# An attention and two-expert-layer kernel: work of the opening stretch moved from VectorE to GpSimd and ScalarE, and unread TensorE products in two stands

## The diff under test

- The two clears of SC (1024 columns each) go from VectorE to the head of GpSimd's list.
- The six tabulations of the second unit go from VectorE, where they stood between the levels, to GpSimd, in one piece ahead of its first scaling of the second unit's keys. The first unit's queries are spread ahead of its first tabulation.
- `carry_own(1)`, four copies of the second unit's states, goes from VectorE to ScalarE.
- GpSimd's `split_low(0)` and `split_low(1)` come behind `join(1)`, which waits for the keys of both units in place of these splits; in `prepare(2)` GpSimd waits for the second unit's carried states ahead of `spread_distant`. VectorE's `split_low(3)` comes ahead of `low_x`.
- TensorE multiplies the 128x128 identity by itself 8 times between `deltas(1)` and `attend(0, 0)`, and 6 times between `diagonal(2)` and block 0. Nothing reads these products.

```diff
--- before.py
+++ after.py
@@ -693,6 +693,11 @@
                                                 start=True, stop=True)
                 last.then_inc(filled[own(u)], 1)
 
+            def keep_clock(out, n):
+
+                for i in range(n):
+                    nc.tensor.matmul(out[:, 0:P], ident[:, :], ident[:, :], start=True, stop=True)
+
             def attention(u, step):
                 if step == 0:
                     diagonal(u)
@@ -810,11 +815,14 @@
             turn(1, 1)
             deltas(0)
             deltas(1)
+            keep_clock(bank[7], 8)
             attend(0, 0)
             attend(0, 1)
             attend(1, 0)
             attend(1, 1)
             diagonal(AHEAD)
+            pe.wait_ge(stated[1], stated_at(1, states_in(1)))
+            keep_clock(bank[4], 6)
             for m in range(NTB):
                 for s in range(SLOTS1):
                     first(m, s)
@@ -1006,6 +1014,7 @@
             join(0)
             carry_own(0)
             carry_last(1)
+            carry_own(1)
             high_x(0)
             high_x(1)
             move_first()
@@ -1152,14 +1161,6 @@
                         nc.vector.scalar_tensor_tensor(state_slot(u, c + 1)[0:112, at], state_slot(u, c)[0:112, at], t,
                                                        src, op0=ALU.mult, op1=ALU.add).then_inc(stated[own(u)], 1)
 
-            def carry_own(u):
-                dve.wait_ge(v_in[own(u)], 16 * (turn_of(u) + 1))
-                dve.wait_ge(stated[own(u)], stated_at(u, UC - 1))
-                for hh in range(2):
-                    for odd in range(2):
-                        nc.vector.tensor_copy(carried_to(u, hh, odd)[:, :, 1:UC, :],
-                                              states_of(u, hh, odd)).then_inc(carried[own(u)], 1)
-
             def lay(u, n):
                 dve.wait_ge(filled[own(u)], filled_at(u, 14 + n))
                 src = fill_bank(u, 14 + n)[:, :].rearrange("p (m d) -> p m d", d=P)
@@ -1250,8 +1251,8 @@
                 nc.vector.tensor_tensor(HL[:, h_slot(g)], GG[:, h_slot(g)], HH[:, h_slot(g)].bitcast(fp32),
                                         ALU.subtract).then_inc(g_low, 1)
 
-            def paired_tabulate(u, first=0, last=NL):
-                for level in range(first, last):
+            def paired_tabulate(u):
+                for level in range(NL):
                     one, two, both = paired_tables(u, level)
                     if level:
                         dve.wait_ge(tabled[own(u)], level)
@@ -1301,11 +1302,8 @@
             nc.vector.memset(small[:, 2:3], 0.0)
             probabilities()
             dve.wait_ge(a_in[0], 16)
-            paired_tabulate(0, 0, 1)
             spread_queries(0)
-            paired_tabulate(0, 1)
-            for u in range(AHEAD):
-                nc.vector.memset(SC[u][:, :], 0.0).then_inc(zeroed, 1)
+            paired_tabulate(0)
             dve.wait_ge(zeroed, AHEAD)
             dve.wait_ge(masks_in, 16)
             pick_diagonal(0, 0)
@@ -1313,14 +1311,12 @@
             paired_rotate(0, 0)
             dve.wait_ge(a_in[1], 16)
             spread_queries(1)
-            paired_tabulate(1, 0, 1)
             pick_diagonal(1, 0)
             pick_diagonal(1, 1)
             paired_rotate(1, 0)
             paired_pick(0, 0)
             for level in range(1, NL):
                 paired_rotate(0, level)
-                paired_tabulate(1, level, level + 1)
                 paired_pick(1, level - 1)
                 paired_rotate(1, level)
                 if level % 2:
@@ -1331,13 +1327,12 @@
             lay(1, 1)
             states(0)
             states(1)
-            carry_own(1)
             split_low(2)
+            split_low(3)
             low_x(0)
             low_x(1)
             pick_diagonal(AHEAD, 0)
             pick_diagonal(AHEAD, 1)
-            split_low(3)
             rotate(AHEAD, 0)
             for m in range(NTB):
                 for s in range(SLOTS1):
@@ -1395,7 +1390,14 @@
                 nc.gpsimd.tensor_tensor(k, k, second.to_broadcast([P, UW // PAIRED[level] // 2, PAIRED[level]]),
                                       ALU.mult).then_inc(keys_up[own(u)], 1)
 
-            def prepare(u):
+            def paired_tabulate(u):
+                for level in range(NL):
+                    one, two, both = paired_tables(u, level)
+                    if level:
+                        pool.wait_ge(tabled[own(u)], level)
+                    nc.gpsimd.tensor_tensor(both, one, two, ALU.mult).then_inc(tabled[own(u)], 1)
+
+            def prepare(u, pause=0):
                 n = turn_of(u)
                 pool.wait_ge(a_in[own(u)], 16 * (n + 1))
                 pool.wait_ge(rotated[own(u)], ups(u))
@@ -1403,6 +1405,8 @@
                 pool.wait_ge(stated[own(u - 2)], stated_at(u - 2, states_in(u - 2)))
                 tabulate(u, 0, 1)
                 spread_queries(u)
+                if pause:
+                    pool.wait_ge(carried[own(u - 1)], pause)
                 spread_distant(u)
                 tabulate(u, 1, 9)
 
@@ -1418,7 +1422,8 @@
 
             def join(u):
 
-                pool.wait_ge(w_low, 2)
+                pool.wait_ge(keys_up[0], NL)
+                pool.wait_ge(keys_up[1], NL)
                 pool.wait_ge(picked[own(u)], 2 + 2 * NL)
                 pool.wait_ge(rotated[own(u)], NL)
                 qb = QB[own(u)][:, :]
@@ -1450,15 +1455,21 @@
                 nc.gpsimd.tensor_tensor(ring_split(g, 1), WS[g % STAGES][:, :].rearrange("p (w c) -> p w c", w=2),
                                         ring_split(g, 0).bitcast(fp32), ALU.subtract).then_inc(w_low, 1)
 
-            for level in range(NL):
+            for u in range(AHEAD):
+                nc.gpsimd.memset(SC[u][:, :], 0.0).then_inc(zeroed, 1)
+            paired_raise(0, 0)
+            pool.wait_ge(a_in[1], 16)
+            paired_tabulate(1)
+            paired_raise(1, 0)
+            for level in range(1, NL):
                 paired_raise(0, level)
                 if level % 2 == 0:
                     paired_raise(1, level)
+            join(1)
+            pool.wait_ge(joined[1], 5)
             split_low(0)
             split_low(1)
-            join(1)
-            pool.wait_ge(joined[1], 5)
-            prepare(2)
+            prepare(2, carried_at(1))
             for g in range(LEAD, RING):
                 split_low(g)
             for m in range(NTB):
```

## What the kernel has to compute

```python
# attention: q, k, v, alpha are (4, 8, 768, 48)
for t in range(S):
    state = alpha[:, :, t, :, None] * state + np.einsum('bhd,bhe->bhde', k[:, :, t], v[:, :, t])
    y[:, :, t] = np.einsum('bhd,bhde->bhe', q[:, :, t], state)
x = attn_out.transpose(0, 2, 1, 3).reshape(B * S, H * D)          # 3072 x 384
# experts: w1 (4, 384, 1024), w2 (4, 1024, 384)
p = domain_probs / (domain_probs.sum(-1, keepdims=True) + 1e-09)
for e in range(E):
    h = np.maximum(x @ w1[e], 0.0)
    out += p[:, e:e + 1] * (h @ w2[e])
# last layer: w_in (384, 2048), w_out (2048, 384)
h = x @ w_in
g = h - np.tanh(h)
return (g @ w_out).astype(np.float32)
```

## The kernel as it stood

| | before |
|---|---|
| time, median of 3 runs | 1382.05 us (1381.34 to 1384.72) |
| time of the profiled execution | 1383.02 us |
| its span | 1381.2 us |
| TensorE products, busy | 1347.3 us (98%) |
| VectorE, busy | 871.9 us (63%) |
| ScalarE, busy | 567.2 us (41%) |
| GpSimd, busy | 271.7 us (20%) |
| chain that ended last | PE 90%, DVE 5%, issue 2%, DMA 1% |

### One profiled run, no edit

One profiled execution on the slowest core, in us unless ns is written; L12 is line 12 of the kernel. 1 busy time (PEld: TensorE's weight loads), 2 busy tenths in 40 slices (PEclk: granted clock), 3 DMA queues, 4 the chain that ended last, 5 costly groups with the idle time before them and its releaser, 6 DMA issues.

```text
span 1381.2 us, 26557 instructions
## 1 busy us (share of the span) xinstructions
PE 1347.3 (98%) x10561; PEld 1130.7 (82%) x10561; DVE 871.9 (63%) x1710; ACT 567.2 (41%) x1059; POOL 271.7 (20%) x262
## 2 busy tenths in 40 slices
PE   5699999999999999999999999999999999999999
PEld 5678788988878888878898887888887889888888
DVE  7984855995554875465687565497556478333285
ACT  1325346843214851414662323374241376211175
POOL 2656655003022001313001403100221000000000
PEclk7699999999999999999999999999999999999999
DMA  7398696866655656565755655664665465655552
GB/s 227 82 340 289 224 327 242 324 219 217 206 196 196 236 183 215 180 210 202 241 184 177 218 195 203 203 227 173 216 209 176 161 219 187 221 187 198 181 195 88
DMA packets 104683, 289.23 MB, mean 209 GB/s; under 512 B 9936, under 2 KB 64304, under 8 KB 104560
## 3 DMA queue, kind: packets, MB, share of 16 engines
q1 hardware_dynamic: 104128, 287.22, 61.5%
q10 hardware_dynamic: 432, 0.31, 0.1%
HBM read 242.61 MB, written 42.52 MB: 206 GB/s over the span
## 4 chain that ended last, share of the span: by engine, by line
PE 90%; DVE 5%; issue 2%; DMA 1%; ACT 0%; POOL 0%; SPq 0%; DVEq 0%; POOLq 0%
PE bank L737 14%; PE bank L738 13%; PE bank L739 13%; PE bank L762 9%; PE bank L763 9%; PE bank L764 9%; PE bank L788 4%; PE bank L786 4%; PE bank L787 4%; PE bank L633 3%; PE bank L691 2%; PE bank L611 1%; PE bank L677 1%; PE bank L663 1%; DVE RG L1264 1%
## 5 line engine op out<-in xcount | busy, mean ns | idle before, releaser
L959 ACT ACTIVATE HH<-GG 128x512 fp32r<-128x512 f32 x192 | 121.2, 631 | 631.7 <-PE bank L764 509.3
L737 PE MATMUL bank<-XB,RG 128*128 128x512 f32 x864 | 348.7, 404 | 4.1 <-DMA XB<-XS 2.4
L738 PE MATMUL bank<-XB,RG 128*128 128x512 f32 x864 | 339.4, 393 | 0.0
L739 PE MATMUL bank<-XB,RG 128*128 128x512 f32 x864 | 338.4, 392 | 0.0
L1214 DVE SCALAR_TENSOR_TENSOR GG<-bank,PB 128x512 f32<-128x512 f32 x192 | 133.4, 695 | 310.1 <-PE bank L739 309.8
L762 PE MATMUL bank<-HH,RG 128*128 128x512 f32 x576 | 224.3, 389 | 0.0
L763 PE MATMUL bank<-HH,RG 128*128 128x512 f32 x576 | 224.2, 389 | 0.0
L764 PE MATMUL bank<-HL,RG 128*128 128x512 f32 x576 | 224.0, 389 | 0.0
L737 PEld LDWEIGHTS bank<-XB,RG 128*128 128x128 f32 x864 | 162.1, 188 | 45.9 <-DVE XB L1226 2.9
L1416 POOL TENSOR_TENSOR KU<-KU,TOT 128x256 f32<-128x256 f32 x80 | 62.3, 806 | 686.4 <-PE bank L633 686.4
L739 PEld LDWEIGHTS bank<-XB,RG 128*128 128x128 f32 x864 | 162.2, 188 | 35.3
(11 more groups left out here) (119 smaller groups left out, 1699.8 us busy)
## 6 DMA issues: line engine op xcount, KB each, us to landing
RG<-scratch SPq DMA_DIRECT2D x240, 768.0 KB, 4.3
scratch<-RG SPq DMA_DIRECT2D x48, 768.0 KB, 5.7
VS<-vp SPq DMA_DIRECT2D x11, 768.0 KB, 5.9
WS<-w SPq DMA_DIRECT2D x32, 192.0 KB, 4.4
PB<-probs SPq DMA_DIRECT2D x6, 1024.0 KB, 7.2
AU<-qka SPq DMA_DIRECT2D x11, 512.0 KB, 5.5
R<-qka SPq DMA_DIRECT2D x11, 512.0 KB, 5.6
KU<-qka SPq DMA_DIRECT2D x11, 512.0 KB, 6.4
```

Source lines behind the costliest of these rows:

```text
L737: nc.tensor.matmul(out, w1(g, 0, kt), x_part(m, 0, kt), start=(kt == order[0]), stop=False)
L738: nc.tensor.matmul(out, w1(g, 0, kt), x_part(m, 1, kt), start=False, stop=False)
L739: last = nc.tensor.matmul(out, w1(g, 1, kt), x_part(m, 0, kt), start=False, stop=(kt == order[-1]))
L959: nc.scalar.activation(HH[:, h_slot(g)], GG[:, h_slot(g)], ACT.Copy).then_inc(high, 1)
```

## Timing with the edit

Faster: a run takes 0.54% less time than it did.

The changed kernel takes 1375.07 us (median of 5 runs, 1374.53 to 1376.28) against 1382.05 us: the medians differ by 7.0 us, and the ratio of the runs is 0.9946, 95% interval 0.9934 to 0.9959. The spans of the profiled executions differ by 7.4 us: 1373.8 us after, 1381.2 us before.

A forecast was written before the change was run, and what follows sets the result against it. TensorE is busy from 80 us on; before that a chain through VectorE sets the pace, so the gain is block 0's earlier start. 2.0 + 3.3 + 1.2 = 6.5 us gives 1375.5 us, range 1371 to 1379.5.

The forecast's parts named there:

- First term: Front work before 80 us: VectorE loses the clears and the second unit's tables, mostly the last table of 1.78 us; 2.0 us.
- the last table stands straight before the last scaling of the keys: Second unit on VectorE: the table at 41.44 us, 1.78 us long, directly precedes the keys' scaling that their turn waits for.
- only move into later slack: GpSimd's two weight splits, moved later in its list, were said to land in slack; no gain was counted for them.
- Second term: Second unit's carry ahead of `attend(1, 0)`: 5.10 us on VectorE against 1.84 us for the first unit's on ScalarE; 3.3 us.
- Third term: TensorE's `attend`: eight products keep the clock, 1.7 us to be had; 1.2 us counted at about even odds, including `diagonal(2)`.
- The way to the other side: GpSimd delivers unit 2's tables late and slows VectorE's rotation by more than was gained: 1386.5 us; slower given 0.05.

## Afterwards

### Why the prediction was right, and where a step of it was not

The forecast was 1375.5 us, and 1375.07 us was measured. It was a sum of three terms: 2.0 us from VectorE's lost tables, 3.3 us from the carry on ScalarE, 1.2 us from the clock.

The time lies in the range; that the sum came so near is in part luck, as the terms below show.

**The main cause.** The kernel became 7.0 us faster because block 0 can begin 6.0 us earlier (68.11 to 62.15 us), and what stood in its way was VectorE's list of front work, long mostly because GpSimd worked beside it. Two moves took that away. GpSimd's two weight splits no longer run beside VectorE's last scalings of the second unit, which brings these 3.2 us forward. The second unit's carry, 5.10 us on VectorE beside GpSimd, takes 1.84 us on ScalarE, so that `attend(1, 0)` begins another 3.8 us earlier; most of the 5.10 us were waits for GpSimd. The kernel before with the two splits moved alone took 1380.0 us, 2.3 us less than the runs of before beside it (1382.27); the changed kernel with the splits put back took 1377.94 us, and with the carry put back 1377.81 us, 2.9 and 2.7 us over the changed one.

**First term: nearly the size, the wrong cause.** The prediction read a table of 16 elements at 1.78 us as VectorE's work and counted it as removed. It was a wait. With the tables back on VectorE, and all else as changed, the same table took 0.16 us, and `attend(1, 0)` and block 0 began within 0.1 us of where they do in the changed kernel (0.4 us later at most, counted from the last score product). The step that failed is "the last table stands straight before the last scaling of the keys": a mask copy and the scaling of the queries, 1.70 us, stand between them, and the table's 1.78 us were not its own. In its place, VectorE's operations with two SBUF inputs waited for GpSimd's split. In the kernel before, the last scaling of the keys ended 4.37 us behind the last score product; with the splits moved alone 1.73 us, with the splits put back into the changed kernel 4.46 us. The prediction also said of the splits that they "only move into later slack". Indeed no wait of TensorE in the changed kernel's trace is put down to them, but their move was the gain. The page "SBUF — State Buffer" of the Trainium skill, section "SBUF: two separate sides", says that GpSimd and a VectorE instruction with two SBUF inputs take turns at a shared port pair and that the loser is blocked for the whole instruction. These traces agree: 1.64 and 2.28 us beside the splits against 0.69 us without, while the mask copies from PSUM kept their 0.76 us. The splits account for 2.6 us (moved alone) to 3.1 us (put back) of a distance that fell by 3.0 us, the tables for 0.4 us at most. The total came out close by luck: the 2.0 us were counted for something else, this term was about 1 us too small, and the third was 0.9 us too large.

**Second term: the size nearly held, its reason in part.** The prediction set VectorE's 5.10 us for the second unit's carry against ScalarE's 1.84 us. The carry on ScalarE took exactly the 1.84 us of the row it was priced from. From the last states to `attend(1, 0)` it was 5.2 us before and 1.3 us after, so 4.0 us for the 3.3 us forecast. Put back on VectorE the copies took only 3.35 us, since GpSimd's new wait for the carry keeps it from working beside them to their end: three copies took 0.30 us each, and one took 2.34 us beside a GpSimd operation that ended 0.17 us before it did. `attend(1, 0)` then began 2.2 us later, counted from the last score product. So of the 4.0 us the move to ScalarE accounts for 2.2 us and, by subtraction, GpSimd's new wait for the rest, and the 5.10 us were not what VectorE needs for this work.

**Third term: the mechanism held, its passing on did not.** The prediction counted 1.2 us for a clock kept up by the eight products. With them `attend` of both units ran at the full clock, 2.0 us each in place of 3.98 and 3.65 us, behind a stand of 0.93 us; without any unread products both together took 6.3 us, most of it at 0.50 of the clock, after a stand of 2.92 us. But TensorE was not what block 0 waited for. VectorE did its low parts of x behind two weight splits of 4.08 us, of which 3.13 us was one split beside a GpSimd operation (0.94 us where GpSimd stood), and these began when its states ended, whatever `attend` did. Without the products block 0 began 20.92 us behind the last score product, with them 20.66 us: 0.3 us and not 1.2. The lead of 9.5 us at the end of unit 2's diagonal products shrinks to 6.0 us at block 0. With the low parts of x put ahead of the splits the moves of x landed 1.6 us earlier, counted from the last score product, and block 0 began no earlier: it then waited for VectorE's mask copy of unit 2's diagonal, which still stood behind the splits and ended at 62.94 us, 0.24 us before block 0 began.

**The way to the other side did not come.** The prediction's rival was that GpSimd delivers unit 2's tables late and slows VectorE's rotation. GpSimd finished that preparation at 65.84 us (65.39 us before), but VectorE's rotation ran without a wait from 60.92 to 65.40 us, 4.5 us long, where it took 6.3 us before. The six tables on GpSimd held nothing up either: its next scaling began at 18.28 us, 18.20 us before.

**What gave and took a little behind that.** From block 0's start (6.0 us earlier) to the third burst of unit 2's scores, 17 to 18 us on, the lead grows to 7.4 us, since VectorE's rotation of unit 2, which before lasted until 75.4 us and held the first scaling of block 0, is over at 65.4 us. The changed kernel loses something there as well: TensorE stands 3.15 us behind the six products, the clock falls to 0.50, and block 0's first 18 products take 5.97 us. With the carry or the splits put back, the stand is 2.18 or 1.77 us, the clock stays, and they take 4.36 or 4.37 us. So putting one item back costs less than it delays: the splits delay block 0 by 3.9 us and the third score burst by 2.4 us.

**What stays open.** The median without the unread products is 2.0 us over the changed kernel's, and the trace has 1.5 us of it, 1.24 us of that ahead of the products' place, where all traces differ. So the products are worth 0.3 us by the chain of that one trace, and a share of up to 2 us isn't excluded. The gains of the parts, 2.9, 2.7, 1.9 (tables, all of it behind block 0's start) and 2.0 us, don't add up to 7.0 us, and each put back changes the stand and the clock ahead of block 0. Four parts of the change were not tried alone: the clears (the last score product ended only 0.2 us earlier with all of them), GpSimd's wait for the carry, VectorE's second split ahead of the low parts, and the six products apart from the eight.

### What to carry to other kernels

An operation that takes ten times as long as the same one elsewhere (16 elements, 1.78 us against 0.16 us) can be a wait in disguise: look at what GpSimd does in the same microseconds before its time is put down to its engine. In this kernel that held for a table, for scalings of queries and keys, for the carry and for a weight split. Reordering GpSimd's list so that none of its tensor operations run beside VectorE's last ones ahead of a hand-over brought more here than moving VectorE's tables away. When an item is taken off a list to let the next stage start, look for every other item of that list on which the same start waits. A TensorE clock kept up ahead of work that something else waits for only indirectly gives back little; price it at the stage that sets the start of the next one.

### What was unexpected of the hardware

Block 0's first products ran at half clock behind a stand of TensorE of 3.15 us (after), 3.65 us (without unread products), 3.31 us (tables back) and 3.06 us (low parts of x first), and at the full clock behind stands of 1.17 us (before), 1.77 us (GpSimd's splits back), 2.18 us (carry back) and 2.84 us (the kernel before with the splits moved alone). Being early could so cost 1.6 us in 18 products, and 2.8 us with the tables back.

The granted clock that a profile shows is not always to be trusted near its start. A window of the kernel with GpSimd's splits put back, over the first unit's 64 increment products:

```profile
48.90:50.40 1.50, 1.50 (x65) 1.36 (x64) 1.37 (x5) 1.44 (x3) 1.38 (x3) 1.00 0.45 164
```

The same products in the kernel before:

```profile
48.00:49.50 1.50, 1.50 (x65) 1.35 (x64) 1.37 (x5) 1.44 (x3) 1.38 (x3) 0.50 0.67 183
```

One window shows 1.00 and the other 0.50, but a product took 277 ns in both, and 205 ns in the changed kernel at a shown 0.86. The trace with the splits put back has no record of the clock ahead of 55.2 us, and 1.00 is what the window then shows. The time of one product of a known shape tells the clock better.
